# Attention heads first and unmixed, outputs scaled after the value product

## The edit

All 32 heads run first, batch by batch, in 35 steps, and all 24 rounds follow unmixed. The exponents are transposed as they are, without being divided by their sums. The reciprocal sums of a head are stored to DRAM from 128 partitions, loaded back as one row broadcast to 64 partitions, and VectorE multiplies the value product by them while it copies it out of PSUM; ScalarE made that copy before. GpSimd makes the low parts of the first expert's weights (32 tiles, in steps 1 to 14) and both parts of the values. The transposed probabilities have one buffer each instead of two. Loops are unrolled, and buffers and PSUM banks are laid out anew.

```diff
-ALONE = 11
-STEPS = NHEAD + 3
...
-EMPTY_LAST = list(range(1, 20))
-PAIR_ROUNDS = ROUNDS // PAIRS
...
+STEPS = NHEAD + 3
+ALONE = STEPS
+BESIDE = (STEPS - ALONE) // HEADS
...
+FIRST_CHUNKS = {}
+_c = 0
+for _j, _n in enumerate([0, 1, 2, 1, 2, 1, 2, 1, 2, 2, 2, 4, 4, 4, 4]):
+    FIRST_CHUNKS[_j] = range(_c, _c + _n)
+    _c += _n
...
+        pt_bank = bank[3:5]
+        o_bank = [bank[5], bank[2]]
+        beside_bank = bank[6:8]
...
-        pt_hi = [sb(f"pt_hi{i}", PTCOLS, F32R, att) for i in range(2)]
-        pt_lo = [sb(f"pt_lo{i}", PTCOLS, F32R, att) for i in range(2)]
+        pt_hi = sb("pt_hi", PTCOLS, F32R, att)
+        pt_lo = sb("pt_lo", PTCOLS, F32R, att)
+        inv_bc = sb("inv_bc", SEQ, stack=att)
...
+            def store_inv(n):
+
+                slot = n % INV_SLOTS
+                sp.wait_ge(inv_done, n + 1)
+                sp.dma_start(inv_dram[slot:slot + 1, :].rearrange("a (u p) -> p (a u)", p=P),
+                             inv[n % 2][:, :]).then_inc(inv_out[slot], 16)
+
+            def load_inv(n):
+
+                slot, half = n % INV_SLOTS, n % 2
+                sp.wait_ge(inv_out[slot], (n // INV_SLOTS + 1) * 16)
+                need(sp, x_done[0], n - 1)
+                need(sp, x_done[1], n - 1)
+                sp.dma_start(inv_bc[half * DH:(half + 1) * DH, :],
+                             inv_dram[slot:slot + 1, 0:SEQ].to_broadcast([DH, SEQ])).then_inc(inv_in[half], 16)
...
+                for j in range(STEPS):
+                    if live(j + 2):
+                        load_bias(j + 2)
+                    if live(j - 1):
+                        store_inv(j - 1)
+                    if j >= 2 and live(j):
+                        load_v(j)
+                    for c in FIRST_CHUNKS.get(j + 1, ()):
+                        if c >= STAGES:
+                            load_chunk(c)
+                    if live(j - 1):
+                        load_inv(j - 1)
+                    if live(j + 4):
+                        load_qk(j + 4)
...
+            def v_split(n):
+                raw = v_raw[n % 2]
+                pool.wait_ge(v_in[n % 2], (n // 2 + 1) * 32)
+                need(pool, o_ready[1], n)
+                pool.wait_ge(v_zeroed, 3)
+                pool.tensor_tensor(v_hi[:, :], raw[:, :], zero[:, 0:1].to_broadcast([P, VCOLS]), ALU.add)\
+                    .then_inc(v_hi_done, 1)
+                pool.wait_ge(v_hi_done, n + 1)
+                pool.tensor_tensor(v_lo[:, :], raw[:, :], v_hi[:, :].bitcast(F32),
...
+            def weights_lo(c):
+                s = c % STAGES
+                _, two, cols = chunk_place(c)
+                dst, hi = (w2_lo, w2_hi) if two else (w1_lo, w1_hi)
+                pool.wait_ge(stage_hi[s], c // STAGES + 1)
+                pool.tensor_tensor(dst[:, cols], stage[s][:, :], hi[:, cols].bitcast(F32), ALU.subtract)\
+                    .then_inc(stage_free[s], 1)
...
+            for j in range(STEPS):
+                if live(j - 2):
+                    v_split(j - 2)
+                if live(j + 2):
+                    q_low(j + 2)
+                    k_low(j + 2)
+                for c in FIRST_CHUNKS.get(j, ()):
+                    weights_lo(c)
...
+            def transposed_hi(n):
                 for b in range(2):
+                    act.wait_ge(pt_ready[b], n + 1)
+                    need(act, o_ready[1], n)
+                    act.activation(pt_hi[:, b * BANKC:(b + 1) * BANKC], pt_bank[b][:, :],
+                                   ACT.Copy).then_inc(pt_hi_done[b], 1)
+
+            def exponents(n):
+                par = n % 2
+                act.wait_ge(neg_max_done, n + 1)
+                for u in range(UNITS):
+                    row = probs[par][0:ROWS[u], PCOL[u]:PCOL[u + 1]]
+                    act.activation(row, row, ACT.Exp, bias=neg_max[par][0:ROWS[u], u:u + 1], scale=SCALE,
+                                   accum_out=sums[par][0:ROWS[u], u:u + 1]).then_inc(exp_done[u], 1)
...
+            for j in range(STEPS):
+                if live(j - 2):
+                    transposed_hi(j - 2)
+                hook(j - 1, 2, piece)
+                if live(j + 2):
+                    make_q_hi(j + 2)
+                if live(j):
+                    exponents(j)
+                for c in FIRST_CHUNKS.get(j, ()):
+                    weights_hi(c)
+                hook(j, 0, piece)
+                hook(j, 1, piece)
+                if j >= ALONE - 1 and (j - ALONE + 1) % HEADS == 0 and j + 1 < STEPS:
+                    group_hi((j - ALONE + 1) // HEADS)
+                if j == STEPS - 4:
+                    group_hi(BESIDE)
...
-                    for u in range(UNITS):
-                        row = probs[pp][0:ROWS[u], PCOL[u]:PCOL[u + 1]]
-                        dve.tensor_scalar(row, row, inv[0:ROWS[u], u:u + 1], None, ALU.mult)\
-                           .then_inc(probs_done[u], 1)
...
+            def reciprocals(n):
+                for u in range(UNITS):
+                    dve.wait_ge(exp_done[u], n + 1)
+                need(dve, inv_done, n)
+                need(dve, inv_out[(n - 2) % INV_SLOTS], ((n - 2) // INV_SLOTS + 1) * 16)
+                dve.tensor_scalar(sums_eps[:, :], sums[n % 2][:, :], 1e-9, None, ALU.add).then_inc(eps_done, 1)
+                dve.wait_ge(eps_done, n + 1)
+                dve.reciprocal(inv[n % 2][:, :], sums_eps[:, :]).then_inc(inv_done, 1)
+
+            def outputs(n):
+
+                b, h = divmod(n, HEADS)
+                half = n % 2
+                rows = slice(half * DH, (half + 1) * DH)
+                dve.wait_ge(inv_in[half], (n // 2 + 1) * 16)
+                for lot, (_, q0, q1) in enumerate(LOTS):
+                    dve.wait_ge(o_ready[lot], n + 1)
+                    dve.tensor_tensor(x_kt[rows, h // 2, b * SEQ + q0:b * SEQ + q1],
+                                      o_bank[lot][0:DH, O_COL[lot]:O_COL[lot] + q1 - q0], inv_bc[rows, q0:q1],
+                                      ALU.mult).then_inc(x_done[lot], 1)
...
+            add_bias(0, 0)
+            add_bias(0, 1)
+            for j in range(STEPS):
+                if live(j):
+                    add_bias(j, 2)
+                    negate_max(j)
+                if live(j + 2):
+                    make_k_hi(j + 2)
+                if live(j - 3):
+                    outputs(j - 3)
+                if live(j - 2):
+                    transposed_lo(j - 2)
+                hook(j - 1, 2, piece)
+                if live(j - 1):
+                    reciprocals(j - 1)
+                if j == 0:
+                    for h in range(HEADS):
+                        scaled_dist(bias_all[:, h * SPAN:(h + 1) * SPAN], h).then_inc(bias_made, 1)
+                if j == 2:
+                    make_shares()
+                hook(j, 0, piece)
+                if live(j + 1):
+                    add_bias(j + 1, 0)
+                    add_bias(j + 1, 1)
+                hook(j, 1, piece)
+                if j >= ALONE - 1 and (j - ALONE + 1) % HEADS == 0 and j + 1 < STEPS:
+                    group_lo((j - ALONE + 1) // HEADS)
+                if j == STEPS - 4:
+                    group_lo(BESIDE)
...
+            def attend(n, lot):
+                pe.wait_ge(v_lo_done, n + 1)
+                pe.wait_ge(pt_lo_done[0], n + 1)
+                pe.wait_ge(pt_lo_done[1], n + 1)
+                need(pe, x_done[lot], n)
+                units, q0, _ = LOTS[lot]
...
+            for j in range(STEPS):
+                if live(j + 1):
+                    scores(j + 1, 0)
+                    scores(j + 1, 1)
+                hook(j, 0, piece)
+                if live(j - 2):
+                    attend(j - 2, 0)
+                    if live(j):
+                        pe.wait_ge(scores_read[2], j + 1)
+                    attend(j - 2, 1)
+                if live(j + 1):
+                    if live(j - 3):
+                        pe.wait_ge(x_done[1], j - 2)
+                    scores(j + 1, 2)
+                hook(j, 1, piece)
+                if live(j - 1):
+                    transposes(j - 1)
+                hook(j, 2, piece)
...
```

More of the change, by code:

```diff
@@ L39 @@
 GROUP = 384
-ROUNDS = NTOK // GROUP
+GROUPS = NTOK // GROUP
 TILES = GROUP // P
@@ L77 @@
 PTCOLS = 2 * BANKC
+STEPS = NHEAD + 3
+ALONE = STEPS
+BESIDE = (STEPS - ALONE) // HEADS
 PARTS = [range(0, 3), range(3, 6), range(6, FT)]
[L82 to L94, removed]
+H = [("h", _f, 0) for _f in range(FT)]
+Y = [[("y", _t, _i) for _i in range(len(PARTS))] for _t in range(TILES)]
+HOOKS = [(None, H[0], H[1]), (H[2], H[3], None), (H[4], H[5], None), (H[6], H[7], None),
+         (Y[0][0], Y[0][1], Y[0][2]), (Y[1][0], Y[1][1], None), (Y[1][2], Y[2][0], None),
+         (Y[2][1], Y[2][2], None)]
+UNITS_A_ROUND = FT + TILES
+FIRST_CHUNKS = {}
[3 more added lines that the diff above has]
+    _c += _n
+assert _c == 2 * CHUNKS
+INV_SLOTS = 4
+S2_ALONE = NHEAD
 def attention_experts(nc, qk, va, vb, dp, w1, w2, out):
```

(226 more changed lines are left out.)

473 lines of the change are left out of this document (116 added, 357 removed).

## What the kernel has to compute

```python
scores = scale * np.matmul(q, k.transpose(0, 1, 3, 2))
scores = np.where(mask, scores + bias[None], -1000000000.0)
scores = scores - np.max(scores, axis=-1, keepdims=True)
attn = np.exp(scores)
attn = attn / (np.sum(attn, axis=-1, keepdims=True) + 1e-09)
x = np.matmul(attn, v).transpose(0, 2, 1, 3).reshape(B * S, H * D)
p = domain_probs / (domain_probs.sum(-1, keepdims=True) + 1e-09)
for e in range(E):
    h = np.maximum(x @ w1[e], 0.0)
    out += p[:, e:e + 1] * (h @ w2[e])
```

## Baseline

| | before |
|---|---|
| median of 3 runs | 1038.36 us |
| range of the runs | 1038.23 to 1040.33 us |
| span of the profiled execution | 1031.0 us |
| TensorE busy | 959.0 us (93%) |
| VectorE busy | 478.1 us (46%) |
| ScalarE busy | 332.4 us (32%) |
| GpSimd busy | 132.2 us (13%) |
| DMA queue, share of 16 engines | 18.2% |

### Its profile

The page is one execution under the profiler, slowest core; times in us unless marked ns, Lnnn a source line. Parts: engine busy times, 40 slices in busy tenths (PEclk is TensorE's granted clock), DMA queues, the critical chain, the costliest instruction groups (busy, mean ns, idle before and its releaser), DMA issues.

```text
span 1031.0 us, 14874 instructions
## 1 busy us (share of the span) xinstructions
PE 959.0 (93%) x5504; PEld 856.2 (83%) x5504; DVE 478.1 (46%) x1146; ACT 332.4 (32%) x848; POOL 132.2 (13%) x115
## 2 busy tenths in 40 slices
PE   3766888888899999999999999999999999999998
PEld 3666776776798899988998899889998899889987
DVE  6999997897952224332222254222222452222221
ACT  4766755564652113221211133111211341112200
POOL 4765433242410000000000000000000000000000
PEclk9988998999999999999999999999999999999999
DMA  7654442433300002110000022000000220000000
GB/s 214 162 129 118 123 105 69 97 82 89 79 20 20 1 1 82 42 42 0 0 0 0 1 82 71 11 0 0 0 0 8 73 62 31 31 21 20 20 31 31
DMA packets 37965, 50.72 MB, mean 49 GB/s; under 512 B 7072, under 2 KB 31392, under 8 KB 37792
## 3 DMA queue, kind: packets, MB, share of 16 engines
q1 hardware_dynamic: 37920, 50.13, 18.2%
HBM read 44.34 MB, written 5.77 MB: 49 GB/s over the span
## 4 chain that ended last, share of the span: by engine, by line
PE 79%; DVE 17%; issue 1%; DMA 1%; SPq 0%; ACT 0%; POOL 0%; DVEq 0%; POOLq 0%; ACTq 0%
PE bank L893 37%; PE bank L879 35%; DVE probs L718 9%; PE bank L819 3%; PE bank L865 3%; DVE probs L684 2%; DVE pt_lo L665 2%; DVE k_hi L640 1%; DVE w_lo L609 1%; PE bank L800 1%; DVE h_lo L741 1%; DMA bias_dram<-bias_all 1%; DVE xg_lo L602 0%; DMA qk_main<-qk 0%; DMA bias<-bias_dram 0%
## 5 line engine op out<-in xcount | busy, mean ns | idle before, releaser
L562 ACT ACTIVATE h_hi<-bank 128x384 fp32r<-128x384 f32 x192 | 94.2, 491 | 566.5 <-PE bank L879 566.5
L879 PE MATMUL bank<-xg_hi,w_hi 128*128 128x384 f32 x768 | 258.7, 337 | 0.1
L879 PE MATMUL bank<-xg_lo,w_hi 128*128 128x384 f32 x768 | 257.0, 335 | 0.0
L879 PE MATMUL bank<-xg_hi,w_lo 128*128 128x384 f32 x768 | 256.9, 335 | 0.0
L893 PE MATMUL bank<-w_hi,h_hi 128*128 128x512 f32 x576 | 230.2, 400 | 6.2 <-DVE acc L750 6.2
L893 PE MATMUL bank<-w_hi,h_lo 128*128 128x512 f32 x576 | 228.5, 397 | 0.0
L893 PE MATMUL bank<-w_lo,h_hi 128*128 128x512 f32 x576 | 228.4, 396 | 0.0
L741 DVE SCALAR_TENSOR_TENSOR h_lo<-bank,h_hi 128x384 fp32r<-128x384 f32 x192 | 106.9, 557 | 238.8 <-ACT h_hi L562 238.8
L879 PEld LDWEIGHTS bank<-xg_hi,w_hi 128*128 128x128 f32 x768 | 144.5, 188 | 1.7 <-issue 0.7
L879 PEld LDWEIGHTS bank<-xg_hi,w_lo 128*128 128x128 f32 x768 | 144.5, 188 | 0.9
L879 PEld LDWEIGHTS bank<-xg_lo,w_hi 128*128 128x128 f32 x768 | 144.3, 188 | 0.0
(11 more groups left out here) (61 smaller groups left out, 895.3 us busy)
## 6 DMA issues: line engine op xcount, KB each, us to landing
stage<-w SPq DMA_DIRECT2D x128, 128.0 KB, 2.3
qk_main<-qk SPq DMA_DIRECT2D x50, 288.0 KB, 4.2
out<-acc SPq DMA_DIRECT2D x18, 256.0 KB, 2.0
qk_aside<-qk SPq DMA_DIRECT2D x14, 288.0 KB, 4.4
bias<-bias_dram SPq DMA_DIRECT2D x30, 128.0 KB, 2.5
v_main<-va SPq DMA_DIRECT2D x27, 128.0 KB, 3.8
bias_dram<-bias_all SPq DMA_DIRECT2D x1, 1024.0 KB, 5.5
v_aside<-va SPq DMA_DIRECT2D x5, 128.0 KB, 3.3
```

Source lines behind the costliest of these rows:

```text
L562: act.activation(h_hi[:, f * GROUP:(f + 1) * GROUP], banks[f % len(banks)][:, 0:GROUP], ACT.Relu).then_inc(h_hi_done[f], 1)
L879: last = pe.matmul(banks[f % len(banks)][:, 0:GROUP], wt[:, w], xt[:, at], start=n == 0, stop=n == 3 * KT - 1)
```

## Timing with the edit

The kernel now needs 19.4% more time.

The kernel after takes 1238.91 us (median of 4 runs, 1236.86 to 1241.23) beside 1038.3 us before in the same session: ratio 1.1942, 95% interval 1.1907 to 1.1977. It is 201 us slower; 1023 us was forecast.

What follows compares the result with a forecast made beforehand. TensorE sets the end: 24 unmixed expert rounds, 802 us, follow heads of 212 us (23 us plus 31 x 6.1) against a break-even of 227, 15 us less than before, hence 1023 us, range 1000 to 1050.

Steps and rivals of the forecast that it cites:

- The split of the time before into expert rounds and heads: Kernel before: 21 unmixed expert rounds take 701 us, three hidden rounds 100 us of TensorE, heads about 227 us net.
- 802 forecast: Experts after the change: all 24 rounds run unmixed at 33.4 us each, 802 us.
- the break-even of 227 us for the heads: Heads before the experts: the change wins only if 32 heads alone take less than 227 us.
- 6.1 us a head: Heads running alone: time per head, including waits along transposes, split, output product and next scores; named the least certain step.
- 23 to start and drain: Heads: about 23 us to start the first head and drain the last, added to 31 x 6.1 us.
- VectorE 5 us: VectorE's work per head: about 5 us after losing normalization and most early weight splits and gaining the scaled output copy.
- GpSimd 5.7 us: GpSimd's work per head: 5.2 us before, plus about 0.9 weight tiles of about 0.6 us, some 5.7 us.
- The rival: SyncE queue: reciprocals' store and load through DRAM hold heads to 7 us, 1051 us in all; slower overall 0.28.
- The other way, GpSimd with its weight tiles: GpSimd: weight tiles ahead of the value split hold heads to 7 us, 1051 us in all; slower overall 0.28.

## Afterwards

### Why the prediction was wrong

- **The main cause.** The heads, now alone, run in loops of waits and not at the pace of a busy engine, and there are two such loops. The outer one is the trip of the reciprocals through DRAM: a head's 2.5 KB, cut into 640 pieces of 4 bytes, take 10.1 us to land, SyncE issues nothing until then, and the loads of the next heads stand behind it; a head takes 12.8 us. Without store and load the kernel takes 1152.7 us instead of 1238.9. The inner one is the double buffer of the probabilities: the bias addition of a head waits for the transposes of the head two before, and VectorE then runs bias addition, key copy, scaled output and low part while TensorE stands; a head takes about 10 us. With a third buffer for the probabilities as well, the kernel takes 1042.4 us, ratio to before 1.0055. Together the two give back 196 of the 201 us.
- **The gains of the two fixes do not add up one by one.** The third buffer alone, with the trip in place, gives 1240.1 us, no gain; the store cut into pieces of 20 bytes alone gives 1153.0 us, as much as leaving the trip out. The slowest loop sets the step, so a fix shows only what lies between it and the next loop.
- **What held.** The split of the time before into expert rounds and heads was right: experts alone took 803 us against 802 forecast. So was the break-even of 227 us for the heads: without store and load and with three buffers they end at 227.4 us, and the time is that of the kernel before within 0.6%. The forecast had them end at 212 us, from 6.1 us a head; that run took 6.4 us a head and 29 us instead of 23 to start and drain. So the price of the work was nearly right for a kernel without the two loops; even then the change is neutral and not 15 us faster.
- **The step that failed** is the 6.1 us a head, for which 12.8 us were measured. It was built as the busiest engine's work (VectorE 5 us, GpSimd 5.7 us) plus a little waiting. Before, VectorE was busy 95% of the time while heads ran alone, so there its work set the pace; taking 2.8 us of it away does not carry that over to the new order. Putting the division back on the probabilities, without store and load, changed nothing (1153.2 against 1152.7 us), which shows that VectorE's load no longer counted while the loop of the two buffers stood.
- **The rival named the right place, and was mis-sized.** The forecast named the store and load in SyncE's queue as one of two ways to a slower kernel, and priced it at 7 us a head; it is 12.8. A store in pieces of 4 bytes had no row in the trace before; the loads of 128 KB and more there landed in 2.3 to 4.4 us, and the stores of 256 KB in 2.0. Cut into 128 pieces of 20 bytes instead of 640 of 4, the same 2.5 KB land in 2.3 us. The Trainium skill, "DMA: Bandwidth & Descriptors", section "Rules for kernel authors", says that a DMA whose last dimension is not contiguous becomes one descriptor per element and should be rearranged. The trace agrees: with the 20-byte rows the profile counts 512 packets fewer a head, which is 640 less 128. The other way, GpSimd with its weight tiles, shows only with both loops out: there the first 13 heads, beside which it makes most of these tiles, follow each other by 7.1 us, the last 19 by 5.8 us, and from 20 to 110 us GpSimd's work is 54% of the chain.
- **The wait was in the code, and not new.** The bias addition asks for the transposes of the head two before (`need(dve, pt_ready[1], n - 1)`). The kernel before had the same two buffers and the same condition, and VectorE stood at it for 0.9 us in all; in the new order, without store and load, it stands there for 139.1 us. The new order puts the bias addition right behind the transposes, which TensorE runs last in its step, and ahead of the low part that TensorE waits for. The forecast followed transposes, split, output product and scores, and left this edge out.
- **The clock amplifies and does not cause.** Without store and load TensorE's granted clock is 0.68 in the heads, a mean between its levels of 1.2 and 2.4 GHz, and TensorE stands idle between bursts there; ten filler products a step, which nothing reads, bring it to 1.00 and the time to 1105.9 us, 47 us less, with the wait still there and 8.6 us a head. Removing the wait brings the clock to 0.94 by itself. The Trainium skill, "TensorE: Matmul & The Clock Gate", section "What's actually happening", says that the gate follows how busy TensorE has been; the fillers agree with that.
- **Left open.** How much of the trip is SyncE standing and how much the store holding what is queued behind it. Issuing the load one step later gave 44 of the 86 us back, but there each store still waited for the one before, and the load's own landing doubled to 8.8 us, so that run does not separate them. No kernel was run that scales its outputs rightly with both loops out, by either way of dividing; so what the smaller work of VectorE is worth by itself, and what the unmixed order costs by itself, is not shown.

### What to carry to other kernels

Before a pipeline is priced by its busiest engine, write down each loop of waits that closes over one step, the DMA queue's own order and every buffer's reuse included; the step is the longest loop. When a fix brings nothing or less than it should, look at the chain again, since a second loop may lie just beneath the first. A transfer of a few bytes per piece between two steps is priced by how it is cut and not by its bytes (10.1 us against 2.3 us for the same 2.5 KB here), and its wait is kept out of a queue that also feeds the next step.

### What the runs showed of the hardware

The store of the reciprocals, 2.5 KB in 4-byte pieces, is reported as landed long after the DMA engines look idle. In the kernel after, the store issued at 222.35 us lands at 233.43; the windows of that step (stretch, length, busy PE, PEld, DVE, ACT and POOL, clock, DMA share, GB/s) show:

```profile
223.50:224.50 1.00, 0.12 (x2) 0.00 (x0) 0.00 (x0) 0.00 (x0) 0.00 (x0) 0.72 1.03 244
...
226.50:227.50 1.00, 0.00 (x0) 0.00 (x0) 0.90 (x2) 0.90 (x3) 0.05 (x1) 0.50 0.15 45
227.50:228.50 1.00, 0.00 (x0) 0.00 (x0) 1.00 (x4) 1.00 (x6) 1.00 (x1) 0.50 0.00 0
...
231.50:232.50 1.00, 1.00 (x11) 1.00 (x11) 0.00 (x0) 0.00 (x0) 0.00 (x0) 0.50 0.00 0
232.50:233.50 1.00, 1.00 (x7) 1.00 (x6) 0.00 (x0) 0.00 (x0) 0.00 (x0) 0.50 0.08 8
```

For five microseconds, 227.5 to 232.5, nothing moves, and the store is not reported as landed. What it waits for in that time, the trace does not show. Over all heads, the loads of the values issued right behind it are reported 8.3 us after their issue (median), 2.3 us in the run without store and load. A DMA share of 0.42 from 220 to 386 us therefore did not mean that the queue had room.
